# ScalarE's and VectorE's order within an iteration, from chunk 21 on, in a fused two-layer MLP kernel

**Profiler page.** The page is one execution under the profiler, slowest core; times in us unless marked ns, Lnnn a source line. Parts: engine busy times, 40 slices in busy tenths (PEclk is TensorE's granted clock), DMA queues, the critical chain, the costliest instruction groups (busy, mean ns, idle before and its releaser), DMA issues.

```text
span 1236.8 us, 19336 instructions
## 1 busy us (share of the span) xinstructions
PE 1200.6 (97%) x5234; PEld 977.6 (79%) x5234; DVE 1166.7 (94%) x1878; ACT 1169.7 (95%) x2197; POOL 1130.1 (91%) x892
## 2 busy tenths in 40 slices
PE   6977999999999999999999999999999999999998
PEld 4644888888888888888888888888888888888876
DVE  8999999999999999999999999999999999999933
ACT  6899999999999999999999999999999999999954
POOL 7889999999999999999999999999998999966664
PEclk9999999999999999999999999999999999999999
DMA  8763241233223133321412333132333221010000
GB/s 198 177 144 67 51 87 39 55 73 88 60 56 78 39 75 73 73 60 48 94 45 61 73 81 67 44 74 57 68 73 73 61 52 44 14 22 23 5 22 18
DMA packets 64774, 80.79 MB, mean 65 GB/s; under 512 B 15832, under 2 KB 42200, under 8 KB 64408
## 3 DMA queue, kind: packets, MB, share of 16 engines
q1 hardware_dynamic: 63464, 77.59, 27.1%
q0 software_dynamic: 1200, 1.97, 1.3%
HBM read 57.49 MB, written 9.98 MB: 55 GB/s over the span
## 4 chain that ended last, share of the span: by engine, by line
PE 90%; DVE 4%; ACT 2%; issue 2%; POOL 1%; DMA 0%; DVEq 0%; ACTq 0%; POOLq 0%
PE h L757 9%; PE acc L774 9%; PE acc L764 9%; PE acc L771 9%; PE acc L768 9%; PE acc L765 9%; PE h L761 9%; PE h L758 9%; PE h L759 9%; PE h L760 9%; DVE early L1262 1%; DVE early L1256 0%; DVE early L1286 0%; ACT early L1009 0%; DVE q_recip L1270 0%
## 5 line engine op out<-in xcount | busy, mean ns | idle before, releaser
L684 POOL TENSOR_TENSOR g_lo<-late,g_hi 128x512 fp32r<-128x512 f32 x255 | 343.8, 1348 | 57.9 <-ACT g_hi L1046 39.5
L674 POOL TENSOR_TENSOR g_lo<-early,g_hi 128x512 fp32r<-128x512 f32 x256 | 345.5, 1350 | 4.4 <-ACT g_hi L1023 4.4
L757 PE MATMUL h<-x_hi,w_in_hi 128*128 128x512 f32 x511 | 202.5, 396 | 19.9 <-DVE early L1286 18.9
L1294 DVE SCALAR_TENSOR_TENSOR late<-late,h 128x512 f32<-128x512 f32 x256 | 174.9, 683 | 42.2 <-ACT late L1034 40.9
L764 PE MATMUL acc<-g_hi,w_out 128*128 128x512 f32 x512 | 200.9, 392 | 0.8 <-DVE x_lo L1300 0.7
L771 PE MATMUL acc<-g_lo,w_out 128*128 128x512 f32 x512 | 199.9, 391 | 1.4 <-POOL g_lo L674 1.4
L774 PE MATMUL acc<-g_lo,w_out 128*128 128x512 f32 x512 | 199.6, 390 | 1.2 <-POOL g_lo L674 1.2
L765 PE MATMUL acc<-g_hi,w_out 128*128 128x512 f32 x512 | 199.5, 390 | 0.0
L768 PE MATMUL acc<-g_hi,w_out 128*128 128x512 f32 x512 | 199.5, 390 | 0.0
L758 PE MATMUL h<-x_lo,w_in_hi 128*128 128x512 f32 x511 | 199.1, 390 | 0.0
L759 PE MATMUL h<-x_hi,w_in_lo 128*128 128x512 f32 x511 | 199.0, 389 | 0.0
(11 more groups left out here) (114 smaller groups left out, 2415.8 us busy)
## 6 DMA issues: line engine op xcount, KB each, us to landing
mix_w<-mix_weights SPq DMA_DIRECT2D x75, 192.0 KB
mix_w<-mix_weights SPq DMA_DIRECT2D x75, 144.0 KB
x_win<-in_x SPq DMA_DIRECT2D x15, 393.0 KB, 3.1
mix_w<-mix_weights SPq DMA_DIRECT2D x60, 96.0 KB
mix_w<-mix_weights SPq DMA_DIRECT2D x60, 72.0 KB
late<-late SPq DMA_DIRECT2D x32, 128.0 KB, 2.3
out_y<-late SPq DMA_DIRECT2D x16, 256.0 KB, 2.0
x_tail_hi<-tail_hi SPq DMA_DIRECT2D x60, 64.0 KB, 2.0
```

The source lines that it names most:

```text
L674: nc.gpsimd.tensor_tensor(g1_lo[p][:, :], neg_g[p], g1_hi[p][:, :].bitcast(F32), ALU.subtract).then_inc(g1_lo_ready, 1)
L684: nc.gpsimd.tensor_tensor(g2_lo[p][:, :], gate[p], g2_hi[p][:, :].bitcast(F32), ALU.subtract).then_inc(g2_lo_ready, 1)
L757: pe.matmul(out[:, :], w_hi[:, cols], hi[:, :], start=True, stop=False)
```

**Old kernel.**

- device time, median of 3: 1240.17 us (1239.45 to 1240.96)
- span of the profiled execution: 1236.8 us
- TensorE matmul busy: 1200.6 us (97%), 5234 instructions
- VectorE busy: 1166.7 us (94%), 1878
- ScalarE busy: 1169.7 us (95%), 2197
- GpSimd busy: 1130.1 us (91%), 892
- chain that ended last, by engine: PE 90%, DVE 4%, ACT 2%

**Task.**

```python
w = np.exp(weight_gen - max); w = w / (sum(w) + 1e-9)
x = einsum('bshk,bskhg->bshg', w, x_unfolded)        # 8192 tokens x 192
# layer 1
h = x @ w_in                                          # 192 -> 2048
P = a[0] + a[1]*h + a[2]*h**2 + a[3]*h**3
Q = 1.0 + abs(b[0])*abs(h) + abs(b[1])*h**2
x = (P / (Q + 1e-6)) @ w_out                          # 2048 -> 192
# layer 2
h = x @ w_in2
y = (h * clip(h + 3.0, 0.0, 6.0) / 6.0) @ w_out2
```

**Modification.** From chunk 21 (ALONE) on, the order of three queues within an iteration differs. ScalarE's begins with ReLU (gate_start), then den_start; g1_round and Abs come ahead of g2_round, and Ln of the same chunk follows, where it was near the start of the next iteration. VectorE's begins with the gate, of the chunk one earlier (GATE_LAG), and recip_t of chunk c follows den_sign of chunk c + 1, where it was ahead of it. GpSimd makes g1_lo ahead of g2_lo, in all iterations. The operations and their operands are the same.

```diff
--- before.py
+++ after.py
@@ -294,10 +294,10 @@
         OUT1_LAG = 4
         IN2_LAG = 1
         OUT2_LAG = 3
-        LN_LAG = 1
         EXP_LAG = 1
         G1_HI_LAG = 2
         RELU_LAG = 1
+        GATE_LAG = 1
         G2_HI_LAG = 1
         M_LAG = 1
         G_LAG = 1
@@ -739,8 +739,8 @@
 
                 for c in range(NC):
                     add_result(c)
+                    g1_rest(c)
                     g2_rest(c)
-                    g1_rest(c)
                     x2_rest(c)
                     x2_sum(c)
                     mixing(c)
@@ -1001,12 +1001,12 @@
                         p = (c - lag) % 2
                         act.activation(den[p], den[p], ACT.Abs).then_inc(den_abs, 1)
 
-                def den_log(c):
-                    if has1(s, c, LN_LAG):
-                        act.wait_ge(den_abs, count(NC, s + 1, c - LN_LAG + 1))
-                        if has1(s, c, LN_LAG + 1):
-                            act.wait_ge(recip_ready, count(NC, s + 1, c - LN_LAG))
-                        act.activation(log_q, den[(c - LN_LAG) % 2], ACT.Ln, bias=Q_ONE).then_inc(log_ready, 1)
+                def den_log(c, lag):
+                    if has1(s, c, lag):
+                        act.wait_ge(den_abs, count(NC, s + 1, c - lag + 1))
+                        if has1(s, c, lag + 1):
+                            act.wait_ge(recip_ready, count(NC, s + 1, c - lag))
+                        act.activation(log_q, den[(c - lag) % 2], ACT.Ln, bias=Q_ONE).then_inc(log_ready, 1)
 
                 def recip_estimate(c):
                     if has1(s, c, EXP_LAG):
@@ -1113,7 +1113,7 @@
                         if n <= EARLY_NUM:
                             num_start(c)
                         den_absolute(c, 1)
-                        den_log(c)
+                        den_log(c, 1)
                         if n > EARLY_NUM:
                             num_start(c)
                         recip_estimate(c)
@@ -1122,21 +1122,22 @@
                         g1_round(c)
                         prepare(c)
                         continue
+                    gate_start(c)
+                    den_start(c)
                     if n == ALONE:
                         den_absolute(c, 1)
-                    den_start(c)
-                    den_log(c)
-                    gate_start(c)
+                        den_log(c, 1)
                     recip_estimate(c)
                     num_start(c)
                     round_mixed(c)
                     round_x2_tail(c)
                     copy_result(c)
+                    copy_layer1(c)
                     prepare(c)
+                    g1_round(c)
+                    den_absolute(c, 0)
                     g2_round(c)
-                    g1_round(c)
-                    copy_layer1(c)
-                    den_absolute(c, 0)
+                    den_log(c, 0)
 
             all_segments(segment)
 
@@ -1287,11 +1288,11 @@
                                                  ALU.add, ALU.mult).then_inc(g1_ready, 1)
 
                 def gate_h(c):
-                    if has2(s, c):
-                        n = c - SHIFT
+                    if has2(s, c, GATE_LAG):
+                        n = c - SHIFT - GATE_LAG
                         dve.wait_ge(gate_ready, count(NC, s, n + 1))
                         p = n % 2
-                        dve.scalar_tensor_tensor(gate[p], gate[p], 6.0, h2_bank(s, c)[:, :], ALU.min,
+                        dve.scalar_tensor_tensor(gate[p], gate[p], 6.0, h2_bank(s, c - GATE_LAG)[:, :], ALU.min,
                                                  ALU.mult).then_inc(g2_ready, 1)
 
                 def rest_layer1(c):
@@ -1344,18 +1345,16 @@
                         prepare(c)
                         quotient(c)
                         continue
-                    if (s + 1) * NC + c == ALONE:
-                        recip_t(c, 1)
+                    gate_h(c)
                     den_sign(c)
+                    recip_t(c, 1)
                     prepare(c)
+                    rest_layer1(c)
                     horner_v(c)
-                    rest_layer1(c)
                     recip_m(c)
                     last_result(c)
                     horner_w(c)
                     quotient(c)
-                    gate_h(c)
-                    recip_t(c, 0)
 
             all_segments(segment)
```

**After the run.** New time over old: 1.0418, so slower.

| | before | after |
|---|---|---|
| device time, median | 1240.31 us (4 runs, 1239.45 to 1240.96) | 1292.08 us (4 runs, 1291.36 to 1293.16) |
| ratio to before, 95% interval | | 1.0418 (1.0403 to 1.0433) |
| span of the profiled execution | 1236.8 us | 1289.6 us |
| VectorE busy | 1166.7 us (94%) | 1180.5 us (92%) |
| ScalarE busy | 1169.7 us (95%) | 1168.4 us (91%) |

The kernel is 4.2% slower, 52 us. The engines have as many instructions as before (TensorE 5234, VectorE 1878, ScalarE 2197); what grew is their idle time. VectorE's busy time is 14 us longer although its instructions are not (the quotient takes 0.68 us on average in both): next to a gap they no longer overlap.

The account below looks back on a forecast made before the run. The prediction took two closed chains across ScalarE and VectorE, 4.63 and 4.64 us against TensorE's 4.53, to bound the kernel; 25 us for iterations plus 25 us for blocks gave 1240 + 50 = 1290 us, predicted as 1288, range 1262 to 1308.

Parts of the forecast that it names:

- two closed chains: Loops across ScalarE and VectorE in the new order, forecast at 4.63 and 4.64 us against TensorE's 4.53 us an iteration.
- TensorE saturated at 4.53 us an iteration before: Steady state before: 1765 matmuls start in 400 us, 20 an iteration, and TensorE never waits there.
- The chains' lengths, 4.63 and 4.64 us: Start-to-start sums: 4.63 us through Abs and six ScalarE steps, 4.64 us through recip_t and VectorE's steps.
- 25 us for 235 plain turns: Loop iterations: both chains exceed TensorE's 4.53 us by 0.1 us, making 25 us over 235 iterations.
- 25 us for the extra operations of a block: VectorE's extras inside the second chain and ScalarE copies exceeding the first's room: 25 us over 14.6 blocks.
- The 1.7 us a block: Estimated loss per block from VectorE's extra operations and two pairs of ScalarE copies.
- Fill and drain hardly change: Start and end of the kernel: the two-layer fill and the drain were forecast to hardly change.
- The other side, 1238 us if the steps overlap by another 0.1 us: Both chains fit under 4.53 us, TensorE stays saturated, refill after chunk 21 shortens; chances: faster 0.08, within 0.2% 0.07.

**Why the prediction was right.**

The prediction read two closed chains across ScalarE and VectorE out of the new order, both 0.1 us longer than TensorE's 4.53 us for an iteration, and forecast 1288 us (1262 to 1308). Measured were 1292.08 us against 1240.31.

**The main cause.** The change makes the engines hand work to each other in loops that take longer than TensorE needs for an iteration. The first loop: num_start (the numerator's start, ScalarE), den_sign (VectorE), Abs and six more ScalarE steps, and num_start again. In the new order only one ScalarE step (g1_round) stands between num_start and Abs, while den_sign has to run in that gap, and g2_round, which filled the gap too, comes behind it. The second loop: num_start, den_sign, recip_t, horner_v, recip_m, horner_w (all VectorE), Exp (ScalarE), num_start; recip_t was not between den_sign and horner_w before. Each loop takes 4.62 to 4.66 us by itself, and TensorE waits for its result. The evidence is a cross of edits. The kernel before with nothing changed but g2_round moved behind Abs: 1285.6 us. The kernel before with nothing changed but recip_t moved behind den_sign: 1285.7 us. All of the change: 1292.1 us. The costs don't add (46 + 46 against 52), as is to be expected of two loops side by side, of which the longer sets the pace. With the change but recip_t put back alone, 1282.4 us; with g2_round put back alone, 1294.2 us; with both put back, 1252.6 us, and plain iterations (those without extra operations of a block) fall from 4.64 to 4.34 us. The kernel before with both moves and nothing else was not run, so that the two make all of the 52 us together is not shown directly.

**TensorE saturated at 4.53 us an iteration before.** Right: from 600 to 1000 us it made 1765 matmuls before, and the first product's weight load waited for the quotient for 0.5 us in all; after, 1684 matmuls and 26.4 us of such waits.

**The chains' lengths, 4.63 and 4.64 us.** Right: 4.64 us from num_start to num_start in the trace after. The links were taken from iterations just ahead of chunk 21, where these waits showed: num_start to den_sign 0.79 us (0.80 after), den_sign to Abs 0.78 (0.78). horner_w to Exp was set at 0.77 and stands at 0.81, as Exp follows ScalarE's own queue by then; the four VectorE steps, set at 2.54, take 2.51. The 0.51 us for a ScalarE step was not worked out from the lines shown, whose only such distance is 0.54; with that for all six the first chain would have come out at 4.81 us. After the change the six take 3.06 us, 0.51 each.

**25 us for 235 plain turns.** Right: over the 233 distances from one num_start to the next, from chunk 22 on, 233 x (4.64 - 4.533) = 24.9 us.

**25 us for the extra operations of a block.** Right in size: the mean distance is 4.752 us, and 233 x (4.752 - 4.64) = 26.1 us. The 1.7 us a block was an estimate given without its working. The trace bears out both its reasons: the 28 iterations with two extra copies on ScalarE are 0.45 us (14 of them) and 0.59 us (the other 14) over 4.64 us, 14.6 us in all, and with recip_t put back ahead of den_sign the kernel was 10 us faster, the part of VectorE's extra operations. What the prediction left out is where this sum comes from. The iterations with two extra ScalarE copies took 5.1 to 5.3 us before as well. Before, plain iterations of 4.37 us paid for them; the change took that room, so costs that were there all along became visible.

**Fill and drain hardly change.** Right: chunk 21's num_start came 0.6 us later, and the part behind the last one is 0.6 us longer.

**The other side, 1238 us if the steps overlap by another 0.1 us.** They don't; den_sign waited for num_start 248 times, and started 0.80 us behind it.

**What the prediction didn't see.** It blamed the two chains for everything, and with both opened (g2_round and recip_t put back) 13 us of loss remain. Two candidates showed. With g2_round put back, Ln stands directly behind the Abs that it reads and starts 0.67 us behind it, where an independent step takes 0.54; the change itself doesn't have this neighbourhood, so this part of the 13 us would be none of its cost. With Ln moved between ReLU and den_start instead, away from both Abs and Exp, the kernel took 1257.6 us and ReLU, at the head of the iteration, waited for TensorE 115 times, 32.3 us. With GpSimd's order put back as well, 1250.6 us, no difference beyond the intervals. How the 13 us divide in a kernel with ReLU put back as well was not tried and stays open.

**What to carry to other kernels.**

Where engines hand work back and forth in an iteration, add up each closed loop, start to start, with the time of a hand-over at each change of engine, and compare it with the pace of the engine that sets the end; a reordering without any new work can lengthen a loop past it. Put at least as many independent steps between a request and its use as the other engine takes to answer. Here Abs can start 1.57 us behind num_start at the earliest. With two ScalarE steps between them it comes about 1.6 us behind anyway; with one it could come at 1.1 us and starts 0.5 us later than that. And look at the plain iterations beside the mean: room in them pays for the heavy ones, and a slight loss there makes all of these appear in the time.

**What the runs showed of the hardware.**

- A result goes from ScalarE to VectorE in 0.80 us, start to start, for an ACTIVATE that the profile gives 0.69 us, so 0.11 us lie between its end and the start of the one that waited; from VectorE to ScalarE it is 0.78 us for 0.75 us. The Trainium skill, "Perfetto Trace Analysis", section "DVE / Act Engine Instruction", says that the reported end is the acknowledgement of the write and that the semaphore spreads after it, outside the reported time; the gaps of 0.03 to 0.11 us in this trace agree.
- Independent steps on ScalarE start 0.47 to 0.57 us apart though each is reported with about 0.6 us, since they overlap. A step that reads its predecessor's output loses the overlap: Abs to Ln 0.67 us against 0.54, Ln to Exp 0.73 against 0.48 to 0.52. A queue with no wait in the list of waits may still lose 0.13 to 0.2 us an iteration in this way, since the gap shows in the starts only.
- The granted clock of TensorE from 80 to 120 us differs between the profiled executions, though the queues of ScalarE and VectorE have the same order up to chunk 21, which begins at 110 to 113 us. With g2_round and recip_t both put back it was 0.74 from 80 to 100 us and 0.77 from 100 to 120 us, with all of the change 0.83 and 0.91, and in the kernel before 0.91 and 1.00; such values are means of stretches at 2.4 and at 1.2 GHz. In that execution chunk 21 began 3.3 us later than before. It was the slowest of the four, 1254.7 us against a median of 1252.6; the loop from chunk 22 on accounts for 12.8 us in it (233 x (4.588 - 4.533)), so the loss of 13 us lies mainly in the loop. With GpSimd's old order the clock was the same 0.74 and 0.77. Why it fell there was not looked into.
